# The opening of a three-stage kernel: another order of mask, weights, zeros and first attention pair

**Profiler page.** How to read it: one execution, slowest core, us unless ns; L and a number is a source line. 1 busy time by engine, 2 the same in 40 slices (tenths; PEclk the granted TensorE clock), 3 DMA queues, 4 the chain that set the end, 5 groups by cost and what they waited for, 6 DMA issues and landing times.

```text
span 1179.5 us, 16542 instructions
## 1 busy us (share of the span) xinstructions
PE 1156.0 (98%) x6432; PEld 941.8 (80%) x6432; DVE 659.6 (56%) x875; ACT 410.3 (35%) x669; POOL 369.2 (31%) x346
## 2 busy tenths in 40 slices
PE   7999999999999999999999999999999999999998
PEld 6788788878878887888887788887888887888887
DVE  4654545555554555542246666667576567566665
ACT  5654433443343444335344222223212223222111
POOL 3653344215434421540034431114241114111110
PEclk9999999999999999999999999999999999999999
DMA  8533344345434433530314544444744445544442
GB/s 257 146 115 94 121 157 143 116 140 181 153 112 146 154 117 139 174 131 36 125 72 158 191 157 156 154 156 172 264 154 154 154 155 185 203 161 161 161 161 107
DMA packets 44139, 176.63 MB, mean 150 GB/s; under 512 B 5024, under 2 KB 5408, under 8 KB 36384
## 3 DMA queue, kind: packets, MB, share of 16 engines
q1 hardware_dynamic: 35136, 84.10, 21.1%
q0 software_dynamic: 7776, 84.94, 19.7%
q10 hardware_dynamic: 1152, 6.55, 1.4%
HBM read 134.68 MB, written 40.89 MB: 149 GB/s over the span
## 4 chain that ended last, share of the span: by engine, by line
PE 88%; DVE 7%; DMA 2%; ACT 1%; issue 1%; POOL 1%; ACTq 0%; DVEq 0%
PE ps L641 9%; PE ps L644 9%; PE ps L643 9%; PE ps L595 8%; PE ps L596 7%; PE ps L597 7%; PE ps L570 7%; PE ps L572 7%; PE ps L571 7%; PE ps L662 5%; PE ps L660 5%; PE ps L661 5%; PE ps L563 2%; PE ps L551 2%; PE ps L538 1%; DMA wv_parts<-w_in_scratch 1%
## 5 line engine op out<-in xcount | busy, mean ns | idle before, releaser
L1043 DVE TENSOR_TENSOR c_half<-ps,c_half 128x512 f32<-128x512 f32 x180 | 124.1, 690 | 78.4 <-PE ps L644 75.5
L988 DVE TENSOR_SCALAR hid<-hid,sb_col 128x512 f32<-128x512 f32 x96 | 67.8, 706 | 162.8 <-ACT hid L795 162.8
L595 PE MATMUL ps<-hid_hi,w_hi 128*128 128x512 f32 x384 | 154.2, 402 | 3.1 <-DVE hid_lo L996 3.1
L570 PE MATMUL ps<-x_hi,w_hi 128*128 128x512 f32 x384 | 153.5, 400 | 0.0
L571 PE MATMUL ps<-x_lo,w_hi 128*128 128x512 f32 x384 | 150.6, 392 | 0.0
L572 PE MATMUL ps<-x_hi,w_lo 128*128 128x512 f32 x384 | 150.5, 392 | 0.0
L596 PE MATMUL ps<-hid_lo,w_hi 128*128 128x512 f32 x384 | 150.1, 391 | 0.0
L597 PE MATMUL ps<-hid_hi,w_lo 128*128 128x512 f32 x384 | 149.8, 390 | 0.0
L469 POOL TENSOR_TENSOR sg<-c_half,sg 128x512 f32<-128x512 f32 x54 | 69.7, 1292 | 222.8 <-ACT sg L853 221.8
L793 ACT ACTIVATE hid<-ps 128x512 f32<-128x512 f32 x96 | 57.3, 597 | 187.5 <-PE ps L572 187.5
L1073 DVE TENSOR_TENSOR acc<-ps,acc 128x512 f32<-128x512 f32 x120 | 81.6, 688 | 62.2 <-PE ps L662 62.1
(11 more groups left out here) (99 smaller groups left out, 1946.7 us busy)
## 6 DMA issues: line engine op xcount, KB each, us to landing
wg_parts<-w_in_scratch POOLq DMA_DIRECT2D x18, 1792.0 KB, 8.9
wv_parts<-w_in_scratch POOLq DMA_DIRECT2D x18, 1792.0 KB, 7.6
w_in_scratch<-y_sb SPq DMA_DIRECT2D x48, 448.0 KB, 2.6
wo<-w_out_scratch POOLq DMA_DIRECT2D x18, 1024.0 KB, 5.2
stage<-w SPq DMA_DIRECT2D x68, 256.0 KB, 3.6
k_sb<-k_t SPq DMA_DIRECT2D x20, 384.0 KB, 3.8
v_sb<-v_t SPq DMA_DIRECT2D x20, 384.0 KB, 3.4
x_scratch<-y_sb ACTq DMA_DIRECT2D x6, 1024.0 KB, 3.9
```

The lines of the kernel that those rows point to most:

```text
L570: nc.tensor.matmul(bank, hi, x_hi[:, k, :], start=(k == 0), stop=False)
L595: nc.tensor.matmul(y_ps[d], hi, hid_hi[:, f % 4, :], start=(f == 0), stop=False)
```

**Timings so far.**

| what | value |
|---|---|
| median of 3 runs | 1181.62 us (1180.78 to 1182.47) |
| profiled execution: own time, span | 1181.36 us, 1179.5 us |
| TensorE busy | 1156.0 us, 98% |
| VectorE, ScalarE, GpSimd busy | 56%, 35%, 31% |
| chain that ended last | TensorE 88%, VectorE 7%, DMA 2% |
| granted clock, whole span; 25 to 32 us | 0.997; 1.00 |
| TensorE busy of the stretches 0 to 7, 7 to 14, 14 to 25 us | 4.27 of 7.00, 5.93 of 7.00, 8.16 of 11.00 us |
| TensorE busy of 32 to 37, 37 to 42, 42 to 50 us | 4.09 of 5.00, 4.28 of 5.00, 7.15 of 8.00 us |
| TensorE busy of 50 to 100 us | 50.00 of 50.00 us |

**Reference program.**

```python
def reference(q, k, v, mem_k, mem_v, ...):            # q: 4 x 8 x 768 x 64
    for each chunk c of 32 queries:
        k_full = concat(mem_k, k[c*32-16 : c*32+40]); v_full likewise
        a = softmax(q_c @ k_full.T / 8)
        out[c] = a @ v_full
    x = out as 3072 x 512
    g = s * relu(x @ w_in) ** 2 + b                   # w_in: 512 x 2048
    x = g @ w_out                                     # 2048 x 512
    return (silu(x @ w_gate) * (x @ w_val)) @ w_out2  # 512 x 1536, 1536 x 512
```

**Change tried.** The first block's mask is loaded as two of its kinds (192 columns) at the head of SyncE's queue, and ScalarE spreads the second kind over three groups; the full mask comes later in one transfer. Two of the three places with zeros go. Weight pieces 3, 4 and 5 are issued among q, k, mask and v of the next block. That block's first pair has its scores, transposes and outputs at steps 1, 3 and 4 instead of 0, 2 and 3; at step 4 its outputs come ahead of the hidden tile. In step 0 ScalarE copies hid_hi ahead of the weight pieces, and in the opening its fourth x part ahead of piece 3. The first block's fourth outputs come one tile earlier.

```diff
+S_STEP, T_STEP, O_STEP = [0, 4, 8, 12], [2, 6, 10, 14], [3, 7, 11, 15]
+STEPS = [([1] + S_STEP[1:], [3] + T_STEP[1:], [4] + O_STEP[1:])] + [(S_STEP, T_STEP, O_STEP)] * (BATCH * SEQ // TB - 1)
...
+            at = MASK_AT[0] * GK
+            sp.dma_start(first_kinds[:, :], mask_in[:, at:at + 2 * GK]).then_inc(first_kinds_in, 16)
             for pair in range(NPAIR):
                 first_qk(pair)
...
-            load_mask(0)
             sp.dma_start(sb_col[:, :], s_b).then_inc(sb_in, 16)
+            load_piece(3)
             load_qk(NPAIR)
+            load_piece(4)
+            sp.dma_start(mask[:, :], mask_in).then_inc(mask_in_sem, 16)
+            load_piece(5)
             load_v(NPAIR)
-            at = 3
+            at = 6
...
 # TensorE, each step of the first layer
+                s_step, t_step, o_step = STEPS[t]
                 for f in range(NF1):
+                    if with_attention and f in o_step and f in s_step:
+                        outputs(first + o_step.index(f), att_ps[:, 0, :])
                     if later(t) or f >= 2:
                         h_tile(t, f)
...
-                    if with_attention and f in O_STEP:
-                        outputs(first + O_STEP.index(f), att_ps[:, 0, :])
+                    if with_attention and f in o_step and f not in s_step:
+                        outputs(first + o_step.index(f), att_ps[:, 0, :])
...
 # TensorE, the opening
                 scores(pair, first_ps[pair], True)
-                if pair == 1:
-                    idle_work(2, first_ps[3][:, 1, :])
...
             outputs(0, first_ps[0][:, 0, :])
-            idle_work(2, first_ps[0][:, 1, :])
             transposes(1, first_ps[1])
...
-            for k in range(2):
-                for f in range(2):
-                    first_tile(f, k)
+            first_tile(0, 0)
+            first_tile(1, 0)
+            first_tile(0, 1)
             outputs(3, first_ps[3][:, 0, :])
+            first_tile(1, 1)
...
 # ScalarE, each step
-                    for n in splits[f]:
-                        split_weight(n)
+                    if f:
+                        for n in splits[f]:
+                            split_weight(n)
...
                     nc.scalar.copy(hid_hi[:, f % 4, :], hid[:, f % 2, :]).then_inc(g_hi_ready, 1)
+                    if f == 0:
+                        for n in splits[f]:
+                            split_weight(n)
...
 # ScalarE, the opening
-            act.dma_start(mask[:, SK:2 * SK], mask_in[:, SK:2 * SK]).then_inc(mask_in_sem[1], 16)
...
-            nc.scalar.copy(first_mask[:, :], mask[:, SK:2 * SK]).then_inc(first_mask_ready, 1)
+            nc.scalar.copy(first_mask[:, 0:GK], first_kinds[:, 0:GK]).then_inc(first_mask_ready, 1)
+            nc.scalar.copy(first_mask[:, GK:SK].rearrange("p (g k) -> p g k", k=GK),
+                           first_kinds[:, GK:2 * GK].unsqueeze(1).to_broadcast([P, NPACK - 1, GK])
+                           ).then_inc(first_mask_ready, 1)
...
+            first_split(NPAIR - 1)
             split_weight(3)
-            first_split(NPAIR - 1)
```

More of the change, by code:

```diff
@@ L66 @@
 MASK_AT = [4, 2, 0]
-S_STEP = [0, 4, 8, 12]
-T_STEP = [2, 6, 10, 14]
-O_STEP = [3, 7, 11, 15]
+S_STEP, T_STEP, O_STEP = [0, 4, 8, 12], [2, 6, 10, 14], [3, 7, 11, 15]
+STEPS = [([1] + S_STEP[1:], [3] + T_STEP[1:], [4] + O_STEP[1:])] + [(S_STEP, T_STEP, O_STEP)] * (BATCH * SEQ // TB - 1)
 EARLY = 6
@@ L104, in build @@
                 first_v = sb("first_v", [GK, NPAIR, 2, NG, HD], F32, first)
+                first_kinds = sb("first_kinds", [P, 2 * GK], F32, first)
                 first_mask = sb("first_mask", [P, SK], F32R, first)
@@ L188, in build @@
         out_ps = [ps[:, i, :] for i in range(4)]
-        mask_in_sem = [sem(f"mask_in_sem{i}") for i in range(2)]
+        mask_in_sem = sem("mask_in_sem")
+        first_kinds_in = sem("first_kinds_in")
         ident_in_sem = sem("ident_in_sem")
@@ L344, in store_out @@
                 sp.dma_start(out_v[j + i // NT * PASSES, i % NT], acc[:, i // NT, i % NT, :]).then_inc(out_stored, 16)
-            def load_mask(half):
-                cols = slice(half * SK, half * SK + SK)
-                sp.dma_start(mask[:, cols], mask_in[:, cols]).then_inc(mask_in_sem[half], 16)
+            at = MASK_AT[0] * GK
+            sp.dma_start(first_kinds[:, :], mask_in[:, at:at + 2 * GK]).then_inc(first_kinds_in, 16)
             for pair in range(NPAIR):
@@ L603, in mlp1_block @@
                 first = NPAIR * (t + 1)
+                s_step, t_step, o_step = STEPS[t]
                 for f in range(NF1):
+                    if with_attention and f in o_step and f in s_step:
+                        outputs(first + o_step.index(f), att_ps[:, 0, :])
                     if later(t) or f >= 2:
                         h_tile(t, f)
-                    if with_attention and f in S_STEP:
-                        pair = S_STEP.index(f)
+                    if with_attention and f in s_step:
+                        pair = s_step.index(f)
                         if pair or later(t):
@@ L612, in mlp1_block @@
                         scores(first + pair, att_ps)
-                    if with_attention and f in O_STEP:
-                        outputs(first + O_STEP.index(f), att_ps[:, 0, :])
+                    if with_attention and f in o_step and f not in s_step:
+                        outputs(first + o_step.index(f), att_ps[:, 0, :])
                     if f >= 2:
                         y_add(t, f - 2)
-                    if with_attention and f in T_STEP:
-                        transposes(first + T_STEP.index(f), att_ps)
+                    if with_attention and f in t_step:
+                        transposes(first + t_step.index(f), att_ps)
                 y_add(t, NF1 - 2)
@@ L673, in put_mask @@
             def put_mask(pair):
-                pe.wait_ge(first_mask_ready, 2)
+                pe.wait_ge(first_mask_ready, 3)
                 for head in range(2):
@@ L786, in mlp1_block @@
                 first = NPAIR * (t + 1)
+                s_step, t_step, o_step = STEPS[t]
                 for f in range(NF1):
-                    if with_attention and f - 1 in T_STEP:
-                        take_pt(first + T_STEP.index(f - 1), att_ps)
+                    if with_attention and f - 1 in t_step:
+                        take_pt(first + t_step.index(f - 1), att_ps)
+                    if with_attention and f in o_step and f in s_step:
+                        take_o(first + o_step.index(f))
                     act.wait_ge(h_ready, NF1 * t + f + 1)
@@ L801, in mlp1_block @@
                     nc.scalar.copy(hid_hi[:, f % 4, :], hid[:, f % 2, :]).then_inc(g_hi_ready, 1)
[L802 to L805, removed]
+                    if f == 0:
+                        for n in splits[f]:
+                            split_weight(n)
+                    if with_attention and f in s_step:
+                        exp(first + s_step.index(f))
+                    if with_attention and f in o_step and f not in s_step:
+                        take_o(first + o_step.index(f))
                     if not with_attention:
@@ L831, in _ @@
             nc.scalar.copy(first_ident[:, :], ident[:, :]).then_inc(first_mask_ready, 1)
-            act.wait_ge(mask_in_sem[1], 16)
-            nc.scalar.copy(first_mask[:, :], mask[:, SK:2 * SK]).then_inc(first_mask_ready, 1)
+            act.wait_ge(first_kinds_in, 16)
+            nc.scalar.copy(first_mask[:, 0:GK], first_kinds[:, 0:GK]).then_inc(first_mask_ready, 1)
+            nc.scalar.copy(first_mask[:, GK:SK].rearrange("p (g k) -> p g k", k=GK),
+                           first_kinds[:, GK:2 * GK].unsqueeze(1).to_broadcast([P, NPACK - 1, GK])
+                           ).then_inc(first_mask_ready, 1)
             for pair in range(3):
@@ L976, in mlp1_block @@
                 first = NPAIR * (t + 1)
+                s_step, t_step, o_step = STEPS[t]
                 for f in range(NF1):
-                    summed = with_attention and f - 1 in S_STEP
-                    scored = with_attention and f in S_STEP
+                    summed = with_attention and f - 1 in s_step
+                    scored = with_attention and f in s_step
                     if summed:
-                        n = first + S_STEP.index(f - 1)
+                        n = first + s_step.index(f - 1)
                         find_sum(n)
@@ L985, in mlp1_block @@
                     if scored:
-                        take_scores(first + S_STEP.index(f), att_ps)
+                        take_scores(first + s_step.index(f), att_ps)
                     dve.wait_ge(square_ready, NF1 * t + f + 1)
@@ L990, in mlp1_block @@
                     if summed:
-                        normalise(first + S_STEP.index(f - 1))
+                        normalise(first + s_step.index(f - 1))
                     if scored:
-                        find_max(first + S_STEP.index(f))
```

(6 more changed lines are left out.)

**Outcome.** The edit hardly moved the run time (+0.26%).

The changed kernel takes 1184.91 us (median of 10 runs, 1182.41 to 1187.64) against 1181.61 us for the kernel before (10 runs, 1180.23 to 1185.28): a ratio of 1.0026, with a 95% interval of 1.0014 to 1.0038. It is slower by about 3 us. The profiled execution has a span of 1182.7 us against 1179.5.

The account below looks back on a forecast made before the run. TensorE, 98% busy, was taken to set the end; 1.3 us from the opening and 0.9 us from the first hidden tiles, together 2.2 to 2.6 us, gave 1179.2 us, with a range of 1177.5 to 1180.9.

Parts of the forecast that it names:

- the price of moving the outputs directly behind the transposes: First hidden tiles: the 0.85 us wait for pt_sb goes, but its 1.01 us copy is bare, 1.2 us lost.
- The wait for hid_lo: First hidden tiles: TensorE's wait of 1.63 us goes with the next block's first pair a step later.
- The later fourth weight piece: First hidden tiles: it may cost 0.4 us before the third tile.
- The opening: Start of the kernel: 1.3 us gained, with first scores about 0.8 us earlier and 0.2 us from the zeros.
- the earlier fourth outputs: Opening: the first block's fourth outputs, one tile earlier, take off the 0.3 us before their last tile.
- A slower kernel: Whole kernel: chance 0.05 of slower, against 0.53 faster and 0.42 same.
- never idle from about 50 us on: TensorE, 98% busy, never idle from about 50 us, so earlier gains or losses carry through to the end.

**Why the change made it slower, and where the forecast failed.**

The main cause: TensorE's outputs of the next block's first attention pair were put directly behind that pair's transposes. TensorE stood still for 2.49 us there, after an earlier wait of 1.45 us ahead of those transposes, and its granted clock then fell from 1.00 to 0.50 for nearly 7 us. With only the order of outputs and hidden tile swapped, the kernel took 1181.44 us instead of 1184.91. With the order kept, and products of zeros filling the two waits without shortening them, it took 1180.99 us: the loss lies in the lower clock behind the waits more than in the standing still. With the pair's old steps it took 1182.44 us. The late pair alone, put into the kernel before, took 1183.56 us against 1181.71, some 1.9 of the 3.3 us; what the rest is, these runs don't resolve.

The sum up to ScalarE's Relu of step 4, its first work on the fifth hidden tile, which came 4.4 us later (56.68 against 52.30 us), from the two traces: opening -0.33; wait for hid_lo, the low part of the first hidden tile, -1.40 (0.23 against 1.63); wait ahead of the transposes +1.45; wait ahead of the outputs +1.64 (2.49 against 0.85); lower clock +3.2, of which 0.8 in the outputs (1.97 against 1.15 us) and 2.4 in the hidden tile (5.18 us from its first product to the next scores, against 2.81). That is +4.6, near the 4.4. Without the clock the same terms make +1.4 us, where the forecast had -2.2. In these two profiles 1.6 us of it came back at the next block: there the kernel before waited 2.29 us ahead of transposes and fell to the lower clock, and the changed kernel waited 2.30 us and did not. The timelines of TensorE, before and after:

```profile
145.27 1.88 PE L551 MATMUL ps<-ident,s_sb 128*96 128x128 f32 x8 [2.29 <-DVE s_sb L944]
...
149.61 1.08 PE L556 MATMUL ps<-ident,s_sb 128*96 128x128 f32 x8 [2.30 <-DVE s_sb L960]
```

The spans differ by 3.2 us, the medians by 3.3.

- The step that failed is the price of moving the outputs directly behind the transposes. The forecast took the wait there for the copy of pt_sb (the turned probabilities) alone, 1.01 us, and priced it at 1.2 us; it had no wait ahead of the transposes, and its sum had no term for the clock behind them. Measured were 2.49 us, 1.45 us and 3.2 us. The copy stands in ScalarE's order behind hid_hi of the same step, and that behind VectorE. The timeline of VectorE and ScalarE in the changed kernel shows what came between the transposes at 45.92 us and the copy:

```profile
43.83 2.03 DVE L960 TENSOR_TENSOR s_sb<-s_sb,row_inv 128x768 f32<-128x768 f32 x1
...
46.39 1.48 DVE L1005 TENSOR_SCALAR hid<-hid,sb_col 128x512 f32<-128x512 f32 x1
47.91 0.62 ACT L811 CAST hid_hi<-hid 128x512 fp32r<-128x512 f32 x1 [1.15 <-DVE hid L1005]
48.43 1.00 ACT L751 COPY pt_sb<-ps 96x1024 f32<-96x1024 f32 x1
```

  The trace of the kernel before already showed that this chain is longer than its last link. Its timeline of TensorE:

```profile
40.72 1.08 PE L551 MATMUL ps<-ident,s_sb 128*96 128x128 f32 x8
```

  These transposes ended at 41.80 us, and the outputs, which waited for the copy, began at 45.40 us, 3.6 us later. A hidden tile filled all but 0.85 us of that. Taking the tile out of the gap lays bare the chain, not only its last link. The old distance isn't the exact price either: it came out at 2.49 us, behind transposes that themselves waited 1.45 us.
- The forecast had no wait ahead of the transposes; there were 1.45 us. On VectorE the pair's maximum now came behind the work of step 1 (37.65 us instead of 35.02), and normalising, the product of 43.83 us shown above, ended at 45.86 us, when TensorE had long come to the transposes. That product took 2.03 us, and 0.95 us in the trace before, so by estimate 1.08 of the 1.45 us are its slowness.
- The wait for hid_lo was forecast to go, 1.63 us; 1.40 us went. This reading was right.
- The later fourth weight piece was priced at 0.4 us; no wait of TensorE shows there.
- The opening was forecast to gain 1.3 us and gave 0.33. The first scores came 1.58 us earlier, but a stretch at half clock from about 15.3 to 22.1 us took that back (16 transposes in 3.65 us against 1.91). In the profile of the kernel with the swapped order the opening kept its full clock (granted 1.00 from 10 to 25 us) and gained as little: there k landed late, and the fourth scores started at 13.43 us. Over the six profiles with this order of loads, two of them with the zeros put back, the first scores came 0.11 to 1.58 us earlier than before, as k landed, and the Relu of step 0 started between 31.11 and 31.64 us, against 31.67. The 0.3 us that the forecast took off for the earlier fourth outputs were no wait of TensorE's products: the row it read is a weight load's idle time, the products there started at 30.39 and 30.70 us, 0.31 us apart instead of 0.23, and TensorE was busy in all of 25 to 32 us.
- A slower kernel had a chance of 0.05 in the forecast. It came by the clock, but not at the first tiles, which stand behind the places of the missing zeros and ran at full clock (granted 1.00 from 25 to 32 us). The fall that cost the time came behind the new waits (0.50 from 51 to 54 us): with zeros in the late pair's two waits, and no wait shorter, the time was 1180.99 us, and the hidden tile took 2.95 us instead of 5.18. The zeros put back in the opening alone left 1183.74 us. In the opening ahead of those tiles the clock fell in three of the four profiles without these zeros and in two of the four with them.
- The forecast held that TensorE is never idle from about 50 us on, so that what it gains or loses before carries through, and the account of the kernel before puts its idle time mostly in the first 50 us. Neither is so: in the trace before it stood idle for 9.1 us of the first 50 and for 14.4 us behind them, 2.29 us of it ahead of the transposes at 145.27 us. The loss of 4.4 us reached the end as 3.2 us.

In these traces the clock stands at one of two levels: in the changed kernel at 0.50 from 51 to 54 us, behind the wait of 2.49 us, and at 1.00 from 57 to 60 us. Products that only keep TensorE busy through a wait can pay: with zeros in the waits the clock was 1.00 from 48 to 57 us, and the time was 1180.99 us against 1184.91.

**What to carry to other kernels.**

Price a wait that a change uncovers from the distance, in the old trace, between the instruction that starts the chain and the one that waits for its end (3.6 us here), not by the last operation in it (1.0 us): the other engines' orders stand in between. The distance is an estimate only; 2.49 us came of it here. A new wait on TensorE can cost more behind it than in it: here the two waits added 3.1 us, and zeros that shortened neither took 3.9 us off the median. So put independent work into it first; the hidden tile in the longer wait brought the time to 1181.44 us. And a gain at the start of a kernel counts only where the next wait that ends last moves with it: with the pair at its old steps the opening was 0.5 us ahead, and the wait for hid_lo grew from 1.63 to 2.25 us.

**What the runs showed of the hardware that was not expected.**

Behind waits of about the same length the clock sometimes fell and sometimes didn't. Ahead of the next block's first transposes TensorE waited 2.26 to 2.31 us in all eight profiles; the clock fell there in two, in the kernel before (2.29 us; granted 0.56 in the mean of 145 to 148 us) and with the swapped order (2.31 us; 0.64), and not in the other six, the changed kernel (2.30 us) among them. At the same place one block later, near 352 to 356 us, it waited 2.26 to 2.69 us, and the clock fell in five of the eight (0.72 to 0.97 in the mean of 351 to 357 us, against 1.00 in the other three). Behind the wait for hid_lo it fell in both profiles where that was 2.24 or 2.25 us, and not in the profile before, where it was 1.63 us. Behind the two waits of the late pair (2.49 us, with 0.76 to 1.45 us shortly before) it fell in all three profiles that had them. What decides it, these runs don't show, and one profile doesn't tell what such a wait costs.

A part of the spread of single executions, up to 10 us within one kernel, goes with the clock. With the swapped order the four quickest of ten executions (1176.57 to 1178.52 us) had a mean granted clock of 0.997 to 0.999, the six others (from 1181.09 us) 0.993 or 0.994. It isn't all of the spread: with the pair's old steps one execution at 1.0 took 1183.34 us.

VectorE's product of 128x768 with row_inv, for the next block's first pair, took 0.95 us in the kernel before and 2.03 to 2.05 us in the seven other profiles, also where the pair stood at its old steps. In the kernel before and in the changed kernel GpSimd was subtracting weight pieces beside it. Where the product took 0.95 us, the subtraction that had begun just before it took 2.11 us, where two of them together took 2.73 us in the changed kernel. So in each of these two traces one of the two was slow; what decides which, was not tested.
